# Blocks of 504 and 496 tokens instead of 502, and input sums made over the raw tiles

## The diff under test

A batch is cut into 12 blocks that cover its 6016 tokens exactly: the first four pairs have blocks of 504 tokens, the last two pairs blocks of 496. Every matmul, activation, VectorE operation and transfer of a pair takes that pair's width. The two scratch tiles of the input sums become one (for the first pair a second one lies in a part of the output tile): `sum3` and `sum4` are written over raw tiles that are no longer needed, and `sum2` over the scratch of `sum1`. The second sum moves to a later step, and in phase B the fourth split and the last two sums move one step later too. The cut diff below leaves out the rest of the helpers, in which `:` or `0:N` becomes `0:Q.cols` or `0:cols` in the same way.

```diff
-Quad = namedtuple("Quad", "s ph b i q nq g hidden")
+Quad = namedtuple("Quad", "s ph b i q nq g hidden cols")
...
     PER_BATCH = 12
-    N = (SEQ // PER_BATCH + 3) // 4 * 4 - 2
+    N = 504
     BLOCKS = BATCHES * PER_BATCH
-    OVERLAP = PER_BATCH * N - SEQ
     PAIRS = PER_BATCH // 2
+    WIDTHS = (N,) * 4 + (N - 8,) * 2
     T = SEQ // P
...
     QUADS = {"A": FH // 2, "B": FP}
-    assert CK == 2 and 0 <= OVERLAP < N <= 512 and N % 2 == 0
+    assert CK == 2 and len(WIDTHS) == PAIRS and 2 * sum(WIDTHS) == SEQ and N <= 512
     assert T == G * (GROUPS - 1) + 2 == G1 * (GROUPS1 - 1) + 1
...
     HI, LO = 0, 1
+
+    def width(i):
+
+        return WIDTHS[i]
...
+        ROW = N * 4
         LINE = 512
-        ROW = N * 4
         CONST = 1152
...
         STMP = after(RAW, 2 * CK * ROW)
-        WORK = after(STMP, 2 * ROW)
+        WORK = after(STMP, ROW)
         OUT = after(WORK, 6 * ROW)
...
         wo = at("wo", [P, 16, 2, C], F32R, WO)
-        xp = at("xp", [P, 11, 2, LINE], F32R, XP)[:, :, :, 0:N]
+        xp = at("xp", [P, 11, 2, LINE], F32R, XP)
         raw = at("raw", [P, 2, CK, N], F32, RAW)
-        stmp = at("stmp", [P, 2, N], F32, STMP)
+        stmp = at("stmp", [P, N], F32, STMP)
+        stmp_first = at("stmp_first", [P, N], F32, OUT + 3 * 2048)
         work = at("work", [P, 6, N], F32, WORK)
-        gp = at("gp", [P, 4, 2, LINE], F32R, GP)[:, :, :, 0:N]
+        gp = at("gp", [P, 4, 2, LINE], F32R, GP)
         out_sb = at("out_sb", [P, 2, CK, N], F32, OUT)
...
-            return (ring[:, 0 if s % 2 == 0 else 2, 0:N], ring[:, 1, 0:N], ring[:, 2 if s % 2 == 0 else 0, 0:N])
+            x, y = (0, 2) if s % 2 == 0 else (2, 0)
+            n = quads[s].cols
+            return ring[:, x, 0:n], ring[:, 1, 0:n], ring[:, y, 0:n]
...
             b, n = divmod(block, PER_BATCH)
-            return b * SEQ + n * N - (OVERLAP if n == PER_BATCH - 1 else 0)
+            return b * SEQ + 2 * sum(WIDTHS[:n // 2]) + n % 2 * width(n // 2)
...
             return first.b, first.ph, first.i
+
+        def second_sum(g):
+
+            return (stmp_first if g == 0 else stmp)[:, 0:width(layer(g)[2])]
+
+        def summed(g, c):
+
+            if c == 2:
+                return stmp[:, 0:width(layer(g)[2])]
+            if c == 3:
+                return second_sum(g)
+            t, k = {0: (0, 0), 1: (0, 1), 4: (1, 0), 5: (0, 1), 6: (1, 1)}[c]
+            return raw[:, t, k, 0:width(layer(g)[2])]
...
                 for t in range(2):
-                    n = b * PER_BATCH + 2 * i + t
+                    n, cols = b * PER_BATCH + 2 * i + t, width(i)
                     if ph == "A":
-                        sp.dma_start(raw[:, t, :, :], v_v[:, :, bass.ds(token0(n), N)]).then_inc(raw_loaded, 16)
+                        sp.dma_start(raw[:, t, :, 0:cols], v_v[:, :, bass.ds(token0(n), cols)]).then_inc(raw_loaded, 16)
                     else:
                         sp.wait_ge(stored[t], 16 * (2 * PAIRS * b + i + 1))
-                        sp.dma_start(raw[:, t, :, :], x2_kept[:, n, :, :]).then_inc(raw_loaded, 16)
+                        sp.dma_start(raw[:, t, :, 0:cols], x2_kept[:, n, :, 0:cols]).then_inc(raw_loaded, 16)
...
                 b, ph, i = layer(g)
-                n = b * PER_BATCH + 2 * i + t
+                n, cols = b * PER_BATCH + 2 * i + t, width(i)
                 sp.wait_ge(evacuated[t], g + 1)
                 if ph == "A":
-                    sp.dma_start(x2_kept[:, n, :, :], out_sb[:, t, :, :]).then_inc(stored[t], 16)
+                    sp.dma_start(x2_kept[:, n, :, 0:cols], out_sb[:, t, :, 0:cols]).then_inc(stored[t], 16)
                 else:
-                    skip = OVERLAP if n % PER_BATCH == PER_BATCH - 1 else 0
-                    sp.dma_start(out_v[:, :, bass.ds(token0(n) + skip, N - skip)], out_sb[:, t, :, skip:N])\
+                    sp.dma_start(out_v[:, :, bass.ds(token0(n), cols)], out_sb[:, t, :, 0:cols])\
                       .then_inc(stored[t], 16)
...
                 w = w7[:, place7(Q.ph, Q.q), :, part, :]
-                x = xp[:, place_x(Q.g, c), :, :]
+                x = xp[:, place_x(Q.g, c), :, 0:Q.cols]
                 return products(out, [(w[:, HI], w[:, LO])], [(x[:, HI], x[:, LO])], first, True)
...
                     w = wo[:, place_wo(f), :, n * P:(n + 1) * P]
-                    ins = products(acc[:, t, n, 0:N], [(w[:, HI], w[:, LO])], [(gp[:, g, HI], gp[:, g, LO])], first, last)
+                    ins = products(acc[:, t, n, 0:Q.cols], [(w[:, HI], w[:, LO])], [(gp[:, g, HI, 0:Q.cols], gp[:, g, LO, 0:Q.cols])],
+                                   first, last)
                 return ins
...
             def x_hi(g, c):
 
+                cols = width(layer(g)[2])
                 if c in (0, 1, 6):
                     act.wait_ge(raw_loaded, 32 * (g + 1))
-                    src = raw[:, c // 6, c if c < 2 else 1, :]
                 else:
                     act.wait_ge(sums_made, 4 * g + (1, 2, 4, 3)[c - 2])
-                    src = stmp[:, (0, 1, 1, 0)[c - 2], :]
+                src = summed(g, c)
...
-                A.activation(xp[:, place_x(g, c), HI, :], src, ACT.Copy).then_inc(x_hi_done, 1)
+                A.activation(xp[:, place_x(g, c), HI, 0:cols], src, ACT.Copy).then_inc(x_hi_done, 1)
...
-                A.activation(work[:, W5, :], banks(Q.s)[1], ACT.Copy).then_inc(m5_kept, 1)
+                A.activation(work[:, W5, 0:Q.cols], banks(Q.s)[1], ACT.Copy).then_inc(m5_kept, 1)
...
                     act.wait_ge(piece_done, 8)
-                A.activation(out_sb[:, t, :, :], acc[:, t, :, 0:N], ACT.Copy).then_inc(evacuated[t], 1)
+                A.activation(out_sb[:, t, :, 0:last.cols], acc[:, t, :, 0:last.cols], ACT.Copy).then_inc(evacuated[t], 1)
...
                     evac_piece(*evac_at(Q))
-                if nxt and 3 <= Q.q <= 6:
-                    x_hi(Q.g + 1, Q.q - 3)
+                if nxt and Q.q in (3, 4, 5, 7):
+                    x_hi(Q.g + 1, (3, 4, 5, 7).index(Q.q))
                 if nxt and Q.q == Q.nq - 1:
...
+                cols = width(layer(g)[2])
                 dve.wait_ge(raw_loaded, 32 * (g + 1))
                 if g > 0:
                     dve.wait_ge(x_lo_done, 7 * g)
-                V.tensor_tensor(stmp[:, 0, :], raw[:, 1, 0, :], raw[:, 1, 1, :], ALU.add).then_inc(sums_made, 1)
+                V.tensor_tensor(stmp[:, 0:cols], raw[:, 1, 0, 0:cols], raw[:, 1, 1, 0:cols], ALU.add).then_inc(sums_made, 1)
             def sum2(g):
+                cols = width(layer(g)[2])
                 dve.wait_ge(sums_made, 4 * g + 1)
-                V.tensor_tensor(stmp[:, 1, :], stmp[:, 0, :], raw[:, 0, 0, :], ALU.subtract).then_inc(sums_made, 1)
+                if g > 0:
+                    dve.wait_ge(x_lo_done, 7 * g + 3)
+                V.tensor_tensor(second_sum(g), stmp[:, 0:cols], raw[:, 0, 0, 0:cols], ALU.subtract).then_inc(sums_made, 1)
             def sum4(g):
-                dve.wait_ge(x_lo_done, 7 * g + 3)
+                cols = width(layer(g)[2])
+                dve.wait_ge(x_lo_done, 7 * g + 2)
                 dve.wait_ge(sums_made, 4 * g + 2)
-                V.tensor_tensor(stmp[:, 0, :], raw[:, 0, 1, :], stmp[:, 1, :], ALU.subtract).then_inc(sums_made, 1)
+                V.tensor_tensor(raw[:, 0, 1, 0:cols], raw[:, 0, 1, 0:cols], second_sum(g), ALU.subtract)\
+                 .then_inc(sums_made, 1)
             def sum3(g):
-                dve.wait_ge(x_lo_done, 7 * g + 4)
+                cols = width(layer(g)[2])
                 dve.wait_ge(sums_made, 4 * g + 3)
-                V.tensor_tensor(stmp[:, 1, :], raw[:, 0, 0, :], raw[:, 1, 0, :], ALU.subtract).then_inc(sums_made, 1)
+                V.tensor_tensor(raw[:, 1, 0, 0:cols], raw[:, 0, 0, 0:cols], raw[:, 1, 0, 0:cols], ALU.subtract)\
+                 .then_inc(sums_made, 1)
             def x_lo(g, c):
                 dve.wait_ge(x_hi_done, 7 * g + c + 1)
-                src = raw[:, c // 6, c if c < 2 else 1, :] if c in (0, 1, 6) else stmp[:, (0, 1, 1, 0)[c - 2], :]
-                x = xp[:, place_x(g, c)]
+                cols = width(layer(g)[2])
+                src = summed(g, c)
+                x = xp[:, place_x(g, c), :, 0:cols]
                 V.tensor_tensor(x[:, LO, :], src, x[:, HI, :].bitcast(F32), ALU.subtract).then_inc(x_lo_done, 1)
             def u4(Q):
...
-                V.tensor_tensor(m5_bank, x, work[:, W5, :], ALU.add).then_inc(u4_made, 1)
+                V.tensor_tensor(m5_bank, x, work[:, W5, 0:Q.cols], ALU.add).then_inc(u4_made, 1)
...
                     sum1(n)
-                    sum2(n)
                 if 2 <= Q.q <= 5:
                     x_lo(n, Q.q - 2)
+                if Q.q == 4:
+                    sum2(n)
                 if Q.q == 6:
...
                     sum1(n)
+                if nxt and Q.q in (4, 5, 6, 8):
+                    x_lo(n, (4, 5, 6, 8).index(Q.q))
+                if nxt and Q.q == 6:
                     sum2(n)
```

(56 more changed lines are left out.)

## The program it belongs to

```python
B, N, C = (2, 6016, 256)                       # q, k, v; d_ff 2048 in the first layer, 1536 in the second
...
qn = q / (np.linalg.norm(q, axis=1, keepdims=True) + 1e-06)
kn = k / (np.linalg.norm(k, axis=1, keepdims=True) + 1e-06)
s = kn.transpose(0, 2, 1) @ qn / tau           # 256 x 256 for each batch
...                                            # a = softmax of s over its rows
x = (v @ a).reshape(B * S, D)
...
h = x @ w_in
x = (h - np.tanh(h)) @ w_out
...
gate = 1.0 / (1.0 + np.exp(-(x @ w_gate)))
val = x @ w_val
return (gate * val @ w2_out).astype(np.float32)
```

## The kernel as it stood

| what | before |
|---|---|
| time, median of 3 runs | 2176.26 us (2175.0 to 2177.05) |
| profiled execution, its own time | 2174.78 us |
| span of the profiled execution | 2172.8 us |
| mean granted clock of TensorE | 0.998 |
| TensorE busy (PE) | 2156.2 us, 99% |
| its weight loads busy (PEld) | 1809.8 us, 83% |
| VectorE busy (DVE) | 1412.7 us, 65% |
| ScalarE busy (ACT) | 1303.2 us, 60% |
| GpSimd busy (POOL) | 318.3 us, 15% |

### Its profile

One profiled execution on the slowest core, in us unless ns is written; L12 is line 12 of the kernel. 1 busy time (PEld: TensorE's weight loads), 2 busy tenths in 40 slices (PEclk: granted clock), 3 DMA queues, 4 the chain that ended last, 5 costly groups with the idle time before them and its releaser, 6 DMA issues.

```text
span 2172.8 us, 27816 instructions
## 1 busy us (share of the span) xinstructions
PE 2156.2 (99%) x9653; PEld 1809.8 (83%) x9653; DVE 1412.7 (65%) x2143; ACT 1303.2 (60%) x2202; POOL 318.3 (15%) x471
## 2 busy tenths in 40 slices
PE   9999999999999999999999999999999999999999
PEld 7788888888888888888888888888888888888887
DVE  5676666666766665666656777777776666666654
ACT  4676666566765564555557666666676555555554
POOL 0432121221670000000044000000067000000000
PEclk9999999999999999999999999999999999999999
DMA  8101212121120010110111101101112001011000
GB/s 292 61 11 68 68 39 68 49 68 63 40 68 21 18 39 0 39 39 1 63 39 53 39 1 39 39 1 39 58 44 63 34 5 39 1 39 39 1 20 19
DMA packets 56795, 93.58 MB, mean 43 GB/s; under 512 B 4432, under 2 KB 40528, under 8 KB 56656
## 3 DMA queue, kind: packets, MB, share of 16 engines
q1 hardware_dynamic: 56656, 91.82, 12.6%
HBM read 67.14 MB, written 24.66 MB: 42 GB/s over the span
## 4 chain that ended last, share of the span: by engine, by line
PE 97%; DVE 1%; ACT 1%; POOL 1%; DMA 1%; issue 0%; SPq 0%; ACTq 0%; DVEq 0%
PE ring L342 51%; PE acc L342 40%; PE acc L524 2%; PE ring L524 2%; PE ring L589 1%; DMA qk_raw<-k 0%; PE acc L589 0%; DMA raw<-x_kept 0%; POOL w L484 0%; PE acc L548 0%; DVE work L1184 0%; ACT out_sb L961 0%; POOL wo L492 0%; DVE gp L1230 0%; DVE work L1199 0%
## 5 line engine op out<-in xcount | busy, mean ns | idle before, releaser
L342 PE MATMUL ring<-xp,w 128*128 128x502 f32 x5040 | 1273.0, 387 | 2.9 <-DVE work L1184 2.8
L342 PEld LDWEIGHTS ring<-xp,w 128*128 128x128 f32 x5040 | 945.2, 188 | 185.0 <-DVE work L1184 5.1
L342 PE MATMUL acc<-gp,wo 128*128 128x502 f32 x4032 | 1033.6, 386 | 1.1 <-ACT out_sb L961 0.4
L342 PEld LDWEIGHTS acc<-gp,wo 128*128 128x128 f32 x4032 | 756.0, 188 | 147.3 <-DVE gp L1230 1.5
L1184 DVE TENSOR_TENSOR work<-ring,work 128x502 f32<-128x502 f32 x240 | 163.3, 680 | 249.2 <-PE ring L342 247.8
L939 ACT ACTIVATE gp<-work 128x502 fp32r<-128x502 f32 x144 | 90.0, 625 | 324.6 <-DVE work L1210 324.6
L1176 DVE TENSOR_TENSOR ring<-ring,work 128x502 f32<-128x502 f32 x240 | 165.2, 688 | 164.4 <-PE ring L342 162.6
L1230 DVE TENSOR_TENSOR gp<-work,gp 128x502 fp32r<-128x502 f32 x240 | 168.0, 700 | 101.3 <-ACT gp L939 92.0
L1235 DVE TENSOR_TENSOR gp<-work,gp 128x502 fp32r<-128x502 f32 x240 | 165.3, 689 | 102.5 <-ACT gp L947 102.5
L870 ACT ACTIVATE work<-ring 128x502 f32<-128x502 f32 x240 | 141.3, 589 | 107.9 <-PE ring L342 107.8
L864 ACT ACTIVATE ring<-ring 128x502 f32<-128x502 f32 x240 | 137.5, 573 | 17.2 <-PE ring L342 1.1
(11 more groups left out here) (100 smaller groups left out, 1596.3 us busy)
## 6 DMA issues: line engine op xcount, KB each, us to landing
raw<-v_t SPq DMA_DIRECT2D x24, 502.0 KB, 5.1
x_kept<-out_sb SPq DMA_DIRECT2D x24, 502.0 KB, 3.0
raw<-x_kept SPq DMA_DIRECT2D x24, 502.0 KB, 5.1
out_t<-out_sb SPq DMA_DIRECT2D x22, 502.0 KB, 3.2
wo_raw<-w_out SPq DMA_DIRECT2D x28, 256.0 KB, 3.0
qk_raw<-q SPq DMA_DIRECT2D x24, 256.0 KB, 2.6
qk_raw<-k SPq DMA_DIRECT2D x24, 256.0 KB, 2.9
qk_raw<-q SPq DMA_DIRECT2D x15, 384.0 KB, 3.5
```

What stands on the lines that cost most here:

```text
L342: ins = nc.tensor.matmul(out, w[c][a], x[c][d], start=first and n == 0, stop=last and n == len(terms) - 1, skip_group_check=True)
```

## Timing with the edit

New time over old: 1.0073, so slower.

The changed kernel takes 2191.81 us (median; 2190.76 to 2192.29) against 2175.65 us for the kernel before: 1.0073 times as long, 95% interval 1.006 to 1.0086. It is slower by 16.2 us. The profiled execution has a span of 2190.1 us, 17.3 us more than before.

The account below looks back on a forecast made before the run. The prediction took TensorE to bound the kernel, so that only the period and number of matmuls count. A saving of 10.1 us on the 496-column matmuls, with nothing charged for the sums, gave 2166.5 us, range 2163 to 2176.

Parts of the forecast that it names:

- The saving that it works out: Matmuls in blocks of 496, 3,024 in all: each was to save 3.33 ns, together 10.1 us.
- as 504 + 32 with columns taken in eights: Matmul period: 536.0 cycles for 502 columns read so; 504 costs the same, 496 takes 528 cycles, 220.00 ns.
- columns one by one: All 9,072 matmuls: mean width 501.33 instead of 502 saves 0.28 ns each, 2.5 us, 2173.7 us; within 0.2%: 0.41.
- The danger that it named: At 23 pair changes, later sums make TensorE wait 1.4 us each: 32.2 us, 2198 us; slower by over 0.2%: 0.07.

## Afterwards

### Why the prediction was wrong

The prediction was 2166.5 us, a gain of 10 us; the kernel takes 2191.8 us, a loss of 16.2 us. (The saving that it works out, 10.1 us from 2176.3 us, gives 2166.2 us; where the other 0.3 us come from it does not say.)

**The main cause is the period of a matmul with 504 columns**, the mean distance from one matmul's start to the next. It is 226.67 ns (544 cycles at 2.4 GHz), where 502 columns take 223.33 ns (536 cycles). Two thirds of the 9,072 matmuls of the two layers became 504 wide: 6,048 x 3.33 ns = 20.2 us. The third that became 496 wide takes the same 223.33 ns as 502 and gives nothing back. The proof is in the two halves of the change run apart: with the widths alone the kernel took 2193.55 us, 19.2 us more than before (ratio 1.0073 to 1.0107), and with the new sums alone, in blocks of 502, it took 2173.66 us against 2174.36 us (0.9986 to 1.0005). In the profiles TensorE was busy 19.9 us longer with the widths alone, and 0.6 us longer with the sums alone.

**What held.** TensorE bounds the kernel: it is busy 99% of the span before and after, and the loss shows in its busy time alone (19.4 us more, with 2.1 us less idle time). The number of matmuls did not change. The sums over the raw tiles cost nothing. With their later places about 2 us of TensorE's waits on VectorE are gone from the profiles (2.8 us before, 0.8 after, 1.2 with the sums alone, 2.9 with the widths alone), which the prediction had not counted. In the time the sums alone made no difference that can be measured.

**The step that failed** is the one from 536 cycles for 502 columns to a law for other widths: "as 504 + 32 with columns taken in eights", so that 504 would cost what 502 do and 496 eight cycles less. One width and one period fit any law of the form columns plus a constant, in steps of any size; that the period was a whole multiple of 8 told nothing of the columns. And the 536 cycles are not the cost of a matmul: the trace of the kernel before has its starts 220, 222, 223 and 228 ns apart in turn, and 223.33 ns is their mean. The term was taken as -3.33 ns for 3,024 matmuls (-10.1 us); it measured +3.33 ns for 6,048 and 0 for 3,024. The alternative that the prediction kept, columns one by one (-2.5 us), is wrong as well: kernels with other widths took 226.67 ns for 498, 510 and 512 columns alike, 225.67 ns for 488, 223.33 ns for 494 and 216.67 ns for 480. The danger that it named, later sums that make TensorE wait at the pair changes, did not come; that 504 columns might be dearer by more than their two columns was none of its cases.

**What is not settled** is why. A matmul's period here is not its columns at 2.4 GHz plus a constant. Fourteen columns more, from 498 to 512, change nothing; two columns more, from 502 to 504, add 8 cycles; six more, from 488 to 494, take 2.3 ns away. It is not the other engines: a stream of matmuls run behind the kernel's last one, with VectorE, ScalarE and the transfers at rest, took 226.6 ns for 504 and 216.6 ns for 480 too. The distances between starts repeat in short cycles (four with 502 columns, two with 494, seven with 488). Each matmul has a weight load of 188 ns that starts as the matmul before it streams; that the two fall into a common rhythm would fit, but no run changed the weight loads, and it stays a guess. Nor is the width the whole account: with blocks of 502 and 500 columns the kernel's ten executions took between 2177.68 and 2196.76 us, and the longest of them, which no profile shows, took more than the periods of the profiled one give (2185.0 us). The Trainium skill, "TensorE: Matmul & The Clock Gate", section "Back-to-back issue gap", says that in a stream of such pairs the spacing is set by both operations; no run here puts that to the test. For one matmul by itself it gives N / 2.4 + 2.5 ns, and as an estimate by that formula 504 and 496 in place of 502 would be a gain. For 512 columns the section has 216 ns by that formula and about 131 ns in a stream of pairs; the traces differ from both (226.67 ns), and they decide.

### What to carry to other kernels

In a kernel that TensorE bounds, a new width of the moving operand is a new period, to be measured before the tiles are laid out around it: here 502 columns were as cheap as 496, and 504 as dear as 512. A stretch of 90 matmuls for each width, put behind the last matmul of a kernel, gave the whole table in one run, and the distance between starts over some ten steps of the chain gave each period to a few hundredths of a ns. The stream is not the last word: it had 223.2 ns for 500 columns, where the kernels with such blocks took 226.67 ns in nearly all their steps. Fewer columns in all (6016 instead of 6024 for each batch) did not make the kernel faster, since the number of matmuls stayed and their period decided.

### What the runs showed of the hardware that was not expected

- The period of a 128x128 matmul with a weight load before each was, at a granted clock of 1.00, 216.67 ns for 480 columns, 225.67 ns for 488, 223.33 ns for 494 and 502, and 226.67 ns for 498, 504, 510 and 512. So 488 columns cost more than 502. Per column 502 is cheaper than 504 (0.4449 against 0.4497 ns), and 512 cheaper than both (0.4427 ns).
- One width can have more than one period: 496 columns took 223.33 ns in some steps and 220.0 ns in others of the same program, and 220.4 and 223.8 ns in two stretches of the stream at the end; 500 columns took 226.67 ns in nearly all steps of two kernels and 223.2 ns in the stream; 488 columns took 220.0 ns for some 50 us of a kernel in which they otherwise took about 225.7 ns. What chooses between them was not tried.
- A period is a mean of distances that repeat: at 502 columns successive starts lie 220, 222, 223 and 228 ns apart in turn, at 494 they alternate between about 218 and 229 ns, at 488 one in seven is 241 ns, and at 504 nearly all are 226 or 227 ns.
